# One step later for the downsampled weighted sum, and fewer loads of v, in an attention and mixture-of-experts kernel

**Profile.** One profiled execution on the slowest core, in us unless ns is written; L12 is line 12 of the kernel. 1 busy time (PEld: TensorE's weight loads), 2 busy tenths in 40 slices (PEclk: granted clock), 3 DMA queues, 4 the chain that ended last, 5 costly groups with the idle time before them and its releaser, 6 DMA issues.

```text
span 966.2 us, 16490 instructions
## 1 busy us (share of the span) xinstructions
PE 849.9 (88%) x5833; PEld 723.4 (75%) x5834; DVE 563.6 (58%) x851; ACT 393.0 (41%) x670; POOL 336.0 (35%) x440
## 2 busy tenths in 40 slices
PE   3777777878999999999999999961999999999996
PEld 2655565667889889979979979950788888888885
DVE  1888878566655655655665665648525536446621
ACT  2655545244443433433443342432525525435521
POOL 4776766233333433432332433311122211222221
PEclk9878888599999999999999999985899999999999
DMA  6678654020000000000000020033536346255101
GB/s 151 156 173 175 156 139 107 13 88 22 1 33 2 0 33 0 0 33 0 0 33 0 0 112 8 1 120 124 173 133 214 96 150 212 69 181 201 45 36 39
DMA packets 90557, 77.97 MB, mean 81 GB/s; under 512 B 65550, under 2 KB 70158, under 8 KB 90512
## 3 DMA queue, kind: packets, MB, share of 16 engines
q1 hardware_dynamic: 83504, 57.97, 20.9%
q0 software_dynamic: 3680, 11.02, 3.3%
q10 hardware_dynamic: 3328, 8.39, 2.7%
HBM read 67.91 MB, written 10.49 MB: 81 GB/s over the span
## 4 chain that ended last, share of the span: by engine, by line
PE 66%; POOL 12%; DVE 9%; issue 6%; ACT 4%; SPq 1%; DMA 1%; POOLq 0%; DVEq 0%; ACTq 0%
PE psum L1194 16%; PE psum L1208 16%; PE psum L1288 13%; PE psum L1305 13%; DVE angle L908 2%; PE psum L1297 2%; POOL v_half L526 2%; POOL probs L539 2%; POOL vd L529 2%; POOL half_sum L512 2%; POOL probs_d L545 2%; PE psum L1223 2%; DVE angle L905 1%; DVE turns L903 1%; ACT angle L714 1%
## 5 line engine op out<-in xcount | busy, mean ns | idle before, releaser
L1194 PE MATMUL psum<-x_hi,w_in 128*128 128x384 f32 x768 | 218.4, 345 | 10.0 <-DVE turns L911 8.9
L1208 PE MATMUL psum<-w_out,g_hi 128*128 128x512 f32 x576 | 182.0, 397 | 9.3 <-ACT x L726 6.4
L1194 PEld LDWEIGHTS psum<-x_hi,w_in 128*128 128x128 f32 x768 | 142.2, 190 | 19.9 <-DVE turns L911 14.1
L714 ACT ACTIVATE angle<-angle 128x384 f32<-128x384 f32 x96 | 50.4, 525 | 257.0 <-DVE angle L908 257.0
L564 POOL TENSOR_SCALAR g_hi<-turns 128x384 fp32r<-128x384 f32 x96 | 53.5, 557 | 290.3 <-DVE turns L911 287.9
L1194 PE MATMUL psum<-x_lo,w_in 128*128 128x384 f32 x384 | 130.7, 340 | 0.0
L1208 PEld LDWEIGHTS psum<-w_out,g_hi 128*128 128x128 f32 x576 | 106.4, 188 | 30.7 <-ACT x L726 6.1
L911 DVE TENSOR_TENSOR turns<-angle,psum 128x384 f32<-128x384 f32 x96 | 53.3, 555 | 120.3 <-ACT angle L716 120.3
L1288 PE MATMUL psum<-w,xg_hi 128*128 128x512 f32 x352 | 114.3, 406 | 1.4 <-DVE xg_lo L1027 1.4
L1305 PE MATMUL psum<-w,hT_hi 128*128 128x512 f32 x352 | 114.1, 405 | 0.0
L1208 PE MATMUL psum<-w_out,g_lo 128*128 128x512 f32 x288 | 113.9, 395 | 0.0
(11 more groups left out here) (153 smaller groups left out, 1284.8 us busy)
## 6 DMA issues: line engine op xcount, KB each, us to landing
raw_e<-in_moe_w_dram SPq DMA_DIRECT2D x64, 512.0 KB, 6.0
v_win<-in_v_dram SPq DMA_DIRECT2D x192, 28.0 KB
q_nat<-in_q_dram SPq DMA_DIRECT2D x32, 144.0 KB, 3.9
k_nat<-in_k_dram SPq DMA_DIRECT2D x32, 144.0 KB, 3.9
v_grp<-in_v_dram SPq DMA_DIRECT2D x32, 144.0 KB
x_rows<-x SPq DMA_DIRECT2D x18, 256.0 KB, 2.0
raw<-in_moe_w_in_dram ACTq DMA_DIRECT2D x8, 512.0 KB, 4.0
raw<-in_moe_w_out_dram ACTq DMA_DIRECT2D x8, 512.0 KB, 3.6
```

Source lines behind the costliest of these rows:

```text
L714: act.activation(angle[r][:, :], angle[r][:, :], ACT.Abs).then_inc(act_step, 1)
L1194: ins = pe.matmul(ps_h[r][:, 0:BT], w_in[:, a, k, cut], x[:, k, :], start=k == 0 and a == 0 and x is x_hi, stop=k == KC - 1 and a == 1)
L1208: ins = pe.matmul(ps_acc[t][:, :], g[r][:, cut], w_out[:, f, a, :], start=f == 0 and g is g_hi and a == 0, stop=f == FC - 1 and g is g_lo)
```

**Old kernel.**

| | us |
|---|---|
| median of 3 runs | 969.61 (968.52 to 971.37) |
| the profiled execution | 967.9 |
| its span, first to last instruction | 966.2 |

**Reference program.**

```python
# q, k, v: [4, 8, 576, 64] float32
q_d, k_d, v_d = mean over groups of 4 rows            # 144 rows
out_d = softmax(q_d k_d^T / 8) v_d, each row repeated 4 times
out_local = softmax(q k^T / 8 where |row - col| < 4) v
x = (out_d + out_local), heads joined: [2304, 512]
h = x @ w_in;  x2 = (h * cos(h)) @ w_out               # 512 -> 2048 -> 512
each row of x2 goes through the one expert of 8 that its gate picks:
out = gate * (relu(x2 @ w1[e]) @ w2[e])                # 512 -> 1024 -> 512
```

**Modification.**

- `weigh_down`, `xd_copy` and `combine` of pair i-1 run in step i: on PE behind the local scores, on ACT ahead of the copies of the turned local probabilities, on DVE between `shift_local` and `inverse_local`. The loops of these three engines run one step further, to i = 16.
- On PE `score_down` now stands ahead of `probs_turn_down`.
- `pT_down_copy` moves from DVE to ACT, ahead of the downsampled exponential.
- On POOL `v_sums` stands first in a step and works on pair i+1 instead of i+2; its second instruction counts the semaphore `vd_done` itself. `v_half_done` takes the place of `pool_step` between the two.
- SP loads `v_grp` of pair i+3 in step i, in one DMA instead of two. `v_win` gets the head ahead of the block in its layout and is loaded in 6 DMAs: per half of the partitions and head one with five windows, and one for the edge window of both heads. A pair takes 11 loads.

```diff
-        v_win = [place(f"v_win{i}", [P, 2 * SETS, 2, D], F32) for i in range(2)]
+        v_win = [place(f"v_win{i}", [P, 2, 2 * SETS, D], F32) for i in range(2)]
...
-        v_pairs = v.rearrange("a (g h) s d -> (a g) s h d", h=2)
-        v_groups = v.rearrange("a (g h) (c p j) d -> (a g) h p c (j d)", h=2, c=2, j=FACTOR)
+        v_groups = v.rearrange("a (g h) (c p j) d -> (a g) p (h c) (j d)", h=2, c=2, j=FACTOR)
+        def v_windows(i, h, b, n):
+            return bass.AP(v.tensor, ((2 * i + h) * S + window_start(b)) * D, [[D, WIN], [QB * D, n], [1, D]])
+        def v_window(i, b):
+            return bass.AP(v.tensor, (2 * i * S + window_start(b)) * D, [[D, WIN], [S * D, 2], [1, D]])
...
             def load_v_groups(i, par):
-                for h in range(2):
-                    sp.dma_start(v_grp[par][:, h, :, :], v_groups[bass.ds(i, 1), h, :, :, :].squeeze(0))\
-                        .then_inc(vg_in[par], 16)
+                sp.dma_start(v_grp[par][:, :, :, :].rearrange("p h c n -> p (h c) n"), v_groups[i, :, :, :]).then_inc(vg_in[par], 16)
             def load_v_windows(i, par):
                 for r in range(2):
                     rows = slice(64 * r, 64 * r + WIN)
-                    edge, first = (0, 1) if r == 0 else (2 * SETS - 1, 0)
-                    s0 = window_start(2 * SETS * r + edge)
-                    sp.dma_start(v_win[par][rows, edge, :, :], v_pairs[i, s0:s0 + WIN, :, :])\
-                        .then_inc(vw_in[par], 16)
-                    for e in range(first, first + 2 * SETS - 1):
-                        s0 = window_start(2 * SETS * r + e)
-                        sp.dma_start(v_win[par][rows, e, :, :], v_pairs[i, s0:s0 + WIN, :, :])\
-                            .then_inc(vw_in[par], 16)
+                    b0 = 2 * SETS * r
+                    edge, inner = (0, 1) if r == 0 else (2 * SETS - 1, 0)
+                    for h in range(2):
+                        sp.dma_start(v_win[par][rows, h, inner:inner + 2 * SETS - 1, :],
+                                     v_windows(i, h, b0 + inner, 2 * SETS - 1)).then_inc(vw_in[par], 16)
+                    sp.dma_start(v_win[par][rows, :, edge, :], v_window(i, b0 + edge)).then_inc(vw_in[par], 16)
...
                     sp.wait_ge(turned, 4 * (i + 3))
                     load_qk(i + 4, i % 2)
-                    sp.wait_ge(vd_done, i + 3)
-                    load_v_groups(i + 4, i % 2)
+                if i >= -1:
+                    sp.wait_ge(vd_done, i + 2)
+                    if i + 3 < PAIR_ALL:
+                        load_v_groups(i + 3, (i + 3) % 2)
...  (POOL)
             for i in range(-2, PAIR_ALL):
                 if 0 <= i + 1 < PAIR_ALL:
+                    v_sums(i + 1)
                     norm_local(i + 1)
                 if i + 2 < PAIR_ALL:
                     group_sums(i + 2, 0)
                     group_sums(i + 2, 1)
-                    v_sums(i + 2)
                 if 0 <= i + 1 < PAIR_ALL:
                     norm_down(i + 1)
...  (ACT)
+            def pT_down_copy(i):
+                act.wait_ge(pT_d, i + 1)
+                at_least(act, pv_d, i)
+                act.activation(probs_dT[:, :, :], ps_pT2[0:DT, :, 0:2 * SD], ACT.Copy).then_inc(pT_d_out, 1)
...
-            for i in range(-2, PAIR_ALL):
+            for i in range(-2, PAIR_ALL + 1):
...
-                if i >= 0:
+                if i >= 1:
+                    xd_copy(i - 1)
+                if 0 <= i < PAIR_ALL:
                     pT_copy(i, 0)
                     pT_copy(i, 1)
...
+                if 0 <= i < PAIR_ALL:
+                    pT_down_copy(i)
                 if 0 <= i + 1 < PAIR_ALL:
                     exp_down(i + 1)
-                if i >= 0:
-                    xd_copy(i)
...  (DVE)
-            for i in range(-2, PAIR_ALL):
+            for i in range(-2, PAIR_ALL + 1):
                 if 0 <= i + 1 < PAIR_ALL:
                     shift_local(i + 1)
+                if i >= 1:
+                    combine(i - 1, 0)
+                    combine(i - 1, 1)
+                if 0 <= i + 1 < PAIR_ALL:
                     inverse_local(i + 1)
-                if 0 <= i + 1 < PAIR_ALL:
                     shift_down(i + 1)
-                if i >= 0:
-                    pT_down_copy(i)
-                if 0 <= i + 1 < PAIR_ALL:
                     inverse_down(i + 1)
-                if i >= 0:
-                    combine(i, 0)
-                    combine(i, 1)
...  (PE)
-            for i in range(-2, PAIR_ALL):
+            for i in range(-2, PAIR_ALL + 1):
...
                     score_local(i + 1)
-                if i >= 0:
+                if i >= 1:
+                    weigh_down(i - 1)
+                if 0 <= i < PAIR_ALL:
                     probs_turn_local(i)
...
-                if i >= 0:
-                    probs_turn_down(i)
                 if 0 <= i + 1 < PAIR_ALL:
                     score_down(i + 1)
-                if i >= 0:
+                if 0 <= i < PAIR_ALL:
+                    probs_turn_down(i)
                     weigh_local(i)
-                    weigh_down(i)
```

More of the change, by code:

```diff
@@ L270, in build @@
         vd_done = sem("vd_done")
+        v_half_done = sem("v_half_done")
         scored_l = sem("scored_l")
@@ L391, in load_qk @@
                     for h in range(2):
-                        sp.dma_start(nat[par][:, :, h, :], src[bass.ds(i, 1), h, :, :, :].squeeze(0))\
-                            .then_inc(qk_in[par], 16)
+                        sp.dma_start(nat[par][:, :, h, :], src[i, h, :, :, :]).then_inc(qk_in[par], 16)
             def load_v_groups(i, par):
-                for h in range(2):
-                    sp.dma_start(v_grp[par][:, h, :, :], v_groups[bass.ds(i, 1), h, :, :, :].squeeze(0))\
-                        .then_inc(vg_in[par], 16)
+                sp.dma_start(v_grp[par][:, :, :, :].rearrange("p h c n -> p (h c) n"), v_groups[i, :, :, :]).then_inc(vg_in[par], 16)
             def load_v_windows(i, par):
@@ L510, in group_sums @@
                 at_least(pool, scored_d, i - 1)
-                n = 6 * i + 2 * m
+                n = 4 * i + 2 * m
                 pool.tensor_tensor(half_sum[:, :, :], v4[:, :, 0:2], v4[:, :, 2:4], ALU.add).then_inc(pool_step, 1)
@@ L521, in v_sums @@
                 par = i % 2
-                pool.wait_ge(vg_in[par], 32 * (i // 2 + 1))
+                pool.wait_ge(vg_in[par], 16 * (i // 2 + 1))
                 at_least(pool, pv_d, i - 1)
                 v4 = v_grp[par][:, :, :, :].rearrange("p h c (j d) -> p (h c) j d", j=FACTOR)
-                n = 6 * i + 4
                 pool.tensor_tensor(v_half[:, :, :, :], v4[:, :, 0:2, :], v4[:, :, 2:4, :], ALU.add)\
-                    .then_inc(pool_step, 1)
-                pool.wait_ge(pool_step, n + 1)
+                    .then_inc(v_half_done, 1)
+                pool.wait_ge(v_half_done, i + 1)
                 pool.tensor_tensor(vd[par][:, :, :], v_half[:, :, 0, :], v_half[:, :, 1, :], ALU.add)\
-                    .then_inc(pool_step, 1)
-                pool.wait_ge(pool_step, n + 2)
-                pool.sem_inc(vd_done, 1)
+                    .then_inc(vd_done, 1)
             def norm_local(i):
@@ L702, in _ @@
                     split_ff(n)
-                if i >= PAIR_ALL - KC:
+                if PAIR_ALL - KC <= i < PAIR_ALL:
                     split_x(0, i - PAIR_ALL + KC)
@@ L855, in inverse_down @@
                 dve.reciprocal(inv_d[i % 2][:, :, :], sum_d[:, :, :]).then_inc(inv_d_done, 1)
[L857 to L860, removed]
             def combine(i, half):
@@ L1138, in weigh_local @@
                 pe.wait_ge(pT_l_out, 2 * i + 2)
-                pe.wait_ge(vw_in[par], 16 * BLOCKS_Q * (i // 2 + 1))
+                pe.wait_ge(vw_in[par], 96 * (i // 2 + 1))
                 at_least(pe, x_out, 2 * i)
@@ L1147, in weigh_local @@
                                 rows = slice(64 * r, 64 * r + WIN)
-                                ins = pe.matmul(ps_x[r][head[h], e * QB:(e + 1) * QB], v_win[par][rows, e, h, :],
+                                ins = pe.matmul(ps_x[r][head[h], e * QB:(e + 1) * QB], v_win[par][rows, h, e, :],
                                                 probsT[rows, h, s * P + 64 * half:s * P + 64 * half + QB],
```

**Estimate beforehand.** Bounds: DVE's own work in nine steps with a weight piece, the DVE-PE loop in five without. Gains of 14.1, 8.5, start 2.9 and tail 1.4 sum to 26.9 us, giving 943 us; own range 936 to 949, with A and B to 957.

**Effect.** Faster: a run takes 2.9% less time than it did.

| | before | after |
|---|---|---|
| median of 4 runs, us | 969.33 | 940.70 (939.14 to 942.13) |
| ratio, 95% interval | | 0.9708 (0.9692 to 0.9724) |
| profiled execution, us | 967.9 | 942.1 |
| its span, us | 966.2 | 940.3 |

The kernel is 2.9% faster, 28.6 us by the medians. The two profiled executions are 25.9 us apart in span (the one after is the slowest of its four), and all of that is there when the feed-forward begins. Its first activation moved from 190.41 to 164.10, 26.3 us earlier.

The account below looks back on a forecast made before the run.

Parts of the forecast that it names:

- DVE with a piece: DVE in nine steps: combine fills the Exp hole, the split waits for kd; beat 8.92 us instead of 10.34.
- ScalarE's copy: Copy of turned downsampled probabilities on ScalarE, 0.5 to 0.9 us, done at 4.5 before the Exp due at 5.3: hidden.
- POOL: v_sums fits into POOL's 1.99 us wait before the norm; POOL's own sum is 7.4 us per step, below both beats.
- PE's loop without a piece: Last five steps, PE no longer waiting for the copy: three at 8.1 us, two at 8.4, range 7.6 to 8.8.
- The loads in the loop: Seven issues fewer on SP, at most 3.1 us per step; its queue doesn't set the beat, so no gain there.
- The start: Up to the second norm: 2.3 us from seven fewer issues, 0.6 from the shorter first beat, together 2.9.
- The tail: Last norm to the feed-forward's first activation: 1.4 us less, 0 to 2; PE's turns no longer behind weigh_down(14).
- (A): Nine steps with a piece: split waits for norm_down, beat 10.35, or loads are the limit; 955.6 us; chance 0.15.
- Its other half: Second case of rival A: DMA engines can't exceed their mean of 0.74 in the loop; same beat, 955.6 us.
- (B): Attention loop: engines nearly level take from each other, beats 9.5 and 8.8, gain 18.8 us: 951; chance 0.17.
- (C): PE stays at 1.2 GHz, all fourteen loop steps take 11.27 us, 9.5 us slower: 979; chance 0.05.
- (D): Only start and tail gain, since an unseen loop holds the beat: 965 to 970 us; chance 0.03.

Follow-up runs that it names:

- the spare work: Changed kernel with one or two spare DVE reductions ahead of each weight piece's split: 943.8 us (ratio 0.9748) with one, 954.8 us (0.9860) with two.

**Why the prediction was right, point by point.**

The mechanism of the loop was right. That the sum came within 0.6 us of the trace owes something to luck: the start was put 2.24 us too high, and the other three terms together 1.65 too low.

**DVE with a piece: right.** Combine in the exponential's hole, the copy's slot back as a wait of 0.75, and the split next to kd are in the trace, and the two experiments on the copy and on the spare work confirm the second and the third. The beat is 8.70 against 8.92. I let the split wait for kd. In fact the split's row starts 0.08 us behind kd's and shows its usual 1.19 while kd shows 1.55, so DVE did not lose the 0.3 us that I charged. The first step before already had this, and I read it as agreeing with "whoever starts first keeps the pair": by the starts that the trace shows it doesn't. norm_down was not stretched either (1.14); it is with one spare reduction (2.07). The nine steps came out near the forecast because two errors cancel: seven steps were 0.22 shorter than 8.92, and two steps with PE at the low clock, for which I had no term, 0.5 longer. I also let DVE run back to back "to the next split (131.0)"; that step has no split, and DVE waits 1.86 us there for the scores. The beat of 10.34 holds all the same, from the step before.

**ScalarE's copy: hidden, as said**, at 0.65 to 0.70 us against the 0.5 to 0.9 allowed. It is neither gain nor loss.

**POOL: mechanism right, price of the alternative not named.** v_sums ahead of the norm costs nothing. What I did not see is that the move was needed: left behind the group sums it costs 5 us. The prediction of the whole is not touched, since it took the move as made.

**PE's loop without a piece: right in size.** The steps are 8.74, 7.89, 7.59, 8.03 and 8.03, 40.28 against 41.1. The first three take 24.22 against 24.3, but the margin in them was used up by one step, in which PE is busy for 8.71 of 8.74 us at a granted clock of 0.75; with the copy on DVE the same step takes 7.58.

**The loads in the loop: the right zero from half a reason.** "SP's queue doesn't set the beat now" is true, as the loads in the kernel before show (1.0003). But I should have carried the 9.0 us that 18 issues need at the start, and the 10.2 us that they take in the loop, against the *new* beat of 8.9 and 8.1. The seven fewer issues are what lets the rest arrive: more than half of the 28 us needs them. Where a bound that is slack now is longer than the predicted beat, it belongs in the sum.

**The start: the step that failed.** I took 2.9 us at the second norm and it gave 0.66. The 0.6 for the shorter first beat came (9.37 to 8.64). The 2.3 for the seven issues did not: the first norm is at 22.89 instead of 22.82. The issues did go (fourteen loads of v stood ahead of the second pair's q and k, not the eleven that I wrote, and now seven do): the last load of the second pair's k is issued by 11.6 instead of 13.2. But the pair's first turn, which waits for it, starts at 15.58, where before it was 15.51. The first pair's turn stands ahead of it:

```profile
7.71 1.20 PE L1082 MATMUL psum<-ident,q_nat 96*128 96x96 f32 x6 [7.71 <-DMA k_nat<-in_k_dram]
```

and in the changed kernel:

```profile
8.43 1.20 PE L1082 MATMUL psum<-ident,q_nat 96*128 96x96 f32 x6 [8.43 <-DMA k_nat<-in_k_dram]
10.19 1.40 SPq L399 DMA_DIRECT2D k_nat<-in_k_dram  x2
...
15.58 1.22 PE L1082 MATMUL psum<-ident,q_nat 96*128 96x96 f32 x6 [4.42 <-DMA k_nat<-in_k_dram]
```

The first pair's loads stand first in both kernels, and the traces still differ there by 0.72 us. Counted from the first pair's turn, the second pair's comes 7.80 to 8.32 us later in the three traces with 18 loads and 6.65 to 7.15 in the eight with 11 in the same order. So the term was too large and not nothing: seven loads fewer bring about 1.1 us, half of the 2.3, and these two traces hide it. The rest is lost between issue and landing: PE starts 4.0 us after the last issue of k instead of 2.3. That points at the data queued ahead, one of my two ends ("0 if the DMA engines are the limit"). Loading q and k first, which moves 0.62 MB and seven issues out of the way, brings 4.3 us at the same place. How much of it is the bytes and how much the issues stays open.
The Trainium skill (DMA: Bandwidth & Descriptors, section Why small descriptors are slow) puts the cost on each 256-byte run, which merging leaves. By that rule only the earlier issue is saved, 1.6 us here, and the 1.1 us of these traces don't exceed it; no run here separates a cost per run.

**The tail: right**, 1.73 against 1.4.

**The rivals.** (A)'s lock does what it says, about 0.5 us beyond where the changed kernel stands. Its other half is refuted: the window from 75.83 to 84.54 moves 197 GB/s where a step before moved 165. (B) did not occur. (C)'s clock did, in two of nine steps, but at 9.48 us and not at 11.27: PE no longer waits for the copy and is busy throughout. At 9.48 all fourteen steps would take 133 us, still less than the 144 of before: by this step (C) was priced too high. (D) is refuted by the table.

**What to carry to other kernels.**

Measure a change's idle resources against the beat that it is meant to reach, not against the present one: seven issues of 0.4 to 0.5 us were free at 10.34 and cost 15 us at 8.70. An instruction that fills a wait cost nothing here and taking it away brought nothing, so fill holes, and do not count the removal of what fills them. Where DVE and GpSimd both work from SBUF, look at which GpSimd instruction is in flight when a long two-input DVE instruction comes up: the second 0.49 us of delay cost 1.15. A term of 1 us at the start needs several traces, and a point to count from that both kernels share.

**What the runs showed of the hardware that was not expected.**

- The mean DMA share of a window can pass 1: it is 1.11 at 214 GB/s between 84.54 and 93.24 of the changed kernel, and 1.22 between 5 and 10 us at 185 GB/s, where the kernel before showed 0.87 at 175. The same holds with only the loads changed: 1.13 at 200. In the loop it is 0.81 at 171 GB/s with 11 loads per pair and 0.62 at 156 with 18. So the share isn't in proportion to the bytes moved, and 1 isn't a ceiling from which to read what is left.
- Executions with the same order of the first loads differ there: the first norm came at 21.76, 22.43, 22.59, 22.73 and 22.89 in five kernels with the same first loads, and the first pair's first turn, whose loads stand first everywhere, at 7.55 to 8.46. A start term under 1 us can't be read from one trace.
- SP needs 0.39 to 0.44 us to issue a load of v_win, and single issues stretch far beyond that: 3.80 us for five at 124.85 of the kernel before, 2.17 otherwise. Its 18 issues fill 8.4 to 10.9 us of a step there.
- Which of a DVE and a GpSimd instruction waits for the other can't be read from the starts alone: kd starts 0.08 us ahead of the split and is the one that waits, 1.55 us instead of 0.42, in the changed kernel as in the earlier trace rows.
- PE can stay near the lower clock while it is busy without a break: 0.54 over 9.48 us of unbroken work, and 0.51 over 10.43.
